# Stage 2 of an attention and two-layer feed-forward kernel: 24 chunks of 512 columns and one of 192 in place of 24 of 500 and one of 480

## The chip, the cores and the metric

The kernel runs on one core of one Trainium2 chip. The metric is the device time of one launch in microseconds; the kernel before took 963.13 us as the median of 3 runs (961.44 to 963.62). Engines are named as the profile names them: PE is TensorE's matmul, PEld its weight load, DVE is VectorE, ACT is ScalarE, POOL is GpSimd, SP is SyncE, which only issues DMAs here.

## What is computed

The reference chains an attention over 32 learned tokens with two feed-forward layers, for 12,480 tokens of 128 channels:

```
h = mab(I, x)                       # 32 inducing tokens attend to all 12480 tokens
x = mab(x, h)                       # every token attends to the 32 results
h = x @ w_in;  g = max(0.01 * h, h);            x = g @ w_out      # 128 -> 2048 -> 128
h = x @ w_in2; g = h / (1 + exp(-1.702 * h));   out = g @ w_out2   # 128 -> 2048 -> 128

mab(q, kv) = softmax(q @ kv.T / sqrt(128)) @ kv
```

Everything is fp32. The kernel multiplies in fp32r (rounded fp32), and keeps the precision by splitting both sides into a rounded part (`hi`) and a rest (`lo`): a product is then three matmuls, `w_lo * x_hi`, `w_hi * x_hi` and `w_hi * x_lo`.

## The kernel before, in words

**Layout.** Channels or hidden units lie on the 128 partitions and tokens along the columns. The 12,480 tokens are four quarters (`QUARTERS`) of 3,120 (`QTOK`).

**Stage 1** (until about 38 us) computes `h` for the 32 inducing tokens. It works on blocks of 120 tokens and doesn't depend on the numbers that the change touches.

**Stage 2** is one software pipeline over chunks. A chunk is a span of `SPAN` tokens of each quarter, so `4 * SPAN` columns: with `SPAN` = 125 there are `CHUNKS` = 25 of them, 24 with 500 columns and a last one, chunk 24, with the 120 tokens per quarter that are left, 480 columns (`span(c)`, `width(c)`). The hidden dimension of 2,048 is 16 tiles (`TILES`) of 128. For each chunk and tile PE does ten fp32r matmuls with the chunk's columns as the moving side, each with a weight tile of 128 by 128 of its own:

- L484, "h1": the first layer's hidden tile, from `g_stack` (the product of `w_in1` and `h`) and `a_stack` (the chunk's softmax weights)
- L464, L465, L467, "out1": the first layer's output, accumulated over the tiles
- L526, L527, L530, "in2": the second layer's hidden tile
- L506, L507, L509, "out2": the second layer's output, accumulated over the tiles

ACT turns h1 into `leaky` (L614; in the first iterations also `relu_hi`, L611 and L612), copies the first layer's output as `y_hi` (L624), and computes gelu twice for each tile, once in fp32 (L632) and once rounded (L633). DVE makes `relu_hi` (L801), `relu_lo` (L803), `y_lo` (L808) and `gelu_lo` (L814), and copies the output from PSUM (L821). The order is written out by hand in `iteration(i)`, p = 0 to 15: iteration i does h1 of chunk i, out1 three tiles later (`LAG_OUT1`), in2 of chunk i - 1 five tiles into the iteration (`LAG_IN2`) and out2 eight tiles into it (`LAG_OUT2`). So iteration 24 mixes chunk 24 (h1, out1) with chunk 23 (in2, out2), and iterations 25 and 26 drain the pipeline. in2 of a tile waits until ACT has emptied the PSUM bank of two tiles before; L509 of a tile waits for DVE's `gelu_lo`.

**Softmax weights.** For four chunks at a time (a group, `GROUPS2`) L428 computes a window of 512 columns per quarter of scores in iterations 2, 6, 10, 14, 18 and 22; DVE and ACT normalise them, and SP copies them with 16 DMAs for each chunk (L289) into `a_stack`, row by row. The last group's window is `TAIL` = 128 columns per quarter. The first two chunks have a way of their own (`first_scores` L434, `turn_first` L441), with tiles of `SPAN` partitions. SP also stores the output (L278); it lies in DRAM in blocks of 120 tokens, so a chunk is stored in pieces (`out_parts`).

Of the kernel before, what the change touches and what calls it, by code (L numbers as in the profile page):

```python
# [6 lines left out]
def attention_moe_kernel(nc, x_transposed, x_blocks, inducing_transposed, w_in1, w_in1_blocks,  # L7
# [7 lines left out]
    C, M = inducing_transposed.shape  # L15
    HIDDEN = w_in1.shape[1]
    QUARTERS = 128 // M
    BLOCKS, _, OUT_TOK = out_chunks.shape
    N = BLOCKS * OUT_TOK
    BLOCK = OUT_TOK // QUARTERS  # L20
    QTOK = N // QUARTERS

    SPAN = 125
    CHUNKS = -(-QTOK // SPAN)
    TOK = QUARTERS * SPAN
    TILES = HIDDEN // 128
    BANK = 512
    PIECES = HIDDEN // BANK
    SQUARE = 32
    SCALE = float(C) ** -0.5  # L30
    SLOPE = 0.01
    EPS = 1e-9
    assert QTOK == BLOCKS * BLOCK and SPAN - BLOCK == 5 and M * QUARTERS == 128 and C == 128 and M == SQUARE

# [2 lines left out]
    LAST = GROUPS - 1  # L39
    WIDE = GROUPS1[0][1] * BLOCK  # L40
    WINDOW = 512
    TAIL = 128
    GROUPS2 = [(g * 4 * SPAN, WINDOW) for g in range(LAST)] + [(QTOK - TAIL, TAIL)]
    assert (CHUNKS - 1) // 4 == LAST and 4 * SPAN <= WINDOW and (CHUNKS - 1) * SPAN >= QTOK - TAIL

# [19 lines left out]
    with ctx:  # L65
        def sb(name, shape, dtype, stack=ctx):
            return stack.enter_context(nc.sbuf_tensor(name, shape, dtype))
# [67 lines left out]
        h_t = sb("h_t", [128, 128], fp32)  # L135
        e0 = sb("e0", [SPAN, 128], fp32)
        a0 = sb("a0", [SPAN, 128], fp32)
# [737 lines left out]
```

How the kernel before makes its waits and increments, by code:

```python
        @block.sync  # L252
# [10 lines left out]
            load_x(3)  # L263
            load_x(4)
            sp.dma_start(w_out2_sb[:, :], w_out2).then_inc(w_out2_loaded, 16)
            load_x(5)
            load_x(6)
            sp.dma_start(w_in1_sb[:, :], w_in1).then_inc(w_in1_loaded, 16)
            for i in range(CHUNKS + 2):
                t = i - 2
                if exists(t):
                    sp.wait_ge(out_copied, t + 1)
                    out = out_sb[:, t % 2, 0:width(t)].rearrange("c (q n) -> c q n", q=QUARTERS)
                    for part in range(out_parts(t)):
                        b = t * SPAN // BLOCK + part
                        begin, end = max(t * SPAN, b * BLOCK), min(t * SPAN + span(t), (b + 1) * BLOCK)
                        sp.dma_start(out_chunks[b, :, :].rearrange("c (q n) -> c q n", q=QUARTERS)[:, :, begin - b * BLOCK:end - b * BLOCK],
                                     out[:, :, begin - t * SPAN:end - t * SPAN]).then_inc(out_stored[t % 2], 16)
                c = i + 1
                if c >= 2 and exists(c):
                    g = c // 4
                    first = c * SPAN - GROUPS2[g][0]
                    sp.wait_ge(stack_turned, 2 * (g + 1))
                    sp.wait_ge(h1_ready, (c - 1) * TILES)
                    for s in range(4):
                        for q in range(QUARTERS):
# [6 lines left out]
        @block.gpsimd  # L294
# [19 lines left out]
            pool.wait_ge(consts_ready, ALL_CONSTS)  # L314
            pool.wait_ge(w_out1_loaded, 16)
            for j in range(PIECES):
```

## Time and profile before

| | |
|---|---|
| median of 3 runs | 963.13 us (961.44 to 963.62) |
| the profiled execution, device time | 962.9 us |
| its span, first to last instruction of the program | 960.2 us |
| PE busy | 951.0 us (99%) |
| weight loads (PEld) busy | 779.4 us (81%) |
| DVE busy | 746.7 us (78%) |
| ACT busy | 680.0 us (71%) |
| mean granted clock of PE | 1.00 |

A row of the profile gives start, duration, engine, line and operation, with the tiles written and read and their shapes. Matmuls are pipelined: a record of 0.39 us overlaps the next one, which starts 0.22 us later. So what a matmul costs is the distance from its start to the next one's, called its pitch below, and not its duration.

### The profile page before, as it was taken

The numbers are of one execution on the slowest core, as the hardware profiler recorded it, in microseconds if no ns is written. First come the engines' busy times: TensorE is split into PE (matmuls) and PEld (weight loads), VectorE is DVE, ScalarE is ACT, GpSimd is POOL, SyncE is SP. The second block draws the span as 40 slices with busy tenths as digits, with TensorE's granted clock in tenths as the row PEclk, the third lists the DMA queues.
The fourth block names the chain that finished last, engine by engine and source line by source line (L and its number), as shares of the span: only waits on it lengthen the run. The fifth ranks groups of instructions, "written<-read, shape, count | busy, mean of one in ns | idle before, by whom it ended". The sixth has DMA issues, their size and how long they took to land.

```text
span 960.2 us, 12424 instructions
## 1 busy us (share of the span) xinstructions
PE 951.0 (99%) x4502; PEld 779.4 (81%) x4502; DVE 746.7 (78%) x1368; ACT 680.0 (71%) x1315; POOL 24.7 (3%) x43
## 2 busy tenths in 40 slices
PE   8999999999999999999999999999999999999998
PEld 6668788888888888888888788888888888888887
DVE  3679788877788777788777789777789877778764
ACT  4587686777686776686766686776686676686766
POOL 6400000000000000000000000000000000000000
PEclk9999999999999999999999999999999999999999
DMA  9200000000000000000000000000000001000000
GB/s 363 81 1 11 18 5 22 15 8 22 17 6 23 15 7 22 17 7 22 15 8 21 14 9 22 13 10 23 13 9 22 10 13 22 4 18 22 4 8 21
DMA packets 47676, 23.67 MB, mean 25 GB/s; under 512 B 43392, under 2 KB 47104, under 8 KB 47104
## 3 DMA queue, kind: packets, MB, share of 16 engines
q1 hardware_dynamic: 47184, 22.39, 8.3%
q8 instruction: 35, 0.57, 0.3%
q10 hardware_dynamic: 432, 0.51, 0.2%
q14 instruction: 25, 0.20, 0.1%
HBM read 10.60 MB, written 6.39 MB: 18 GB/s over the span
## 4 chain that ended last, share of the span: by engine, by line
PE 96%; ACT 2%; DVE 1%; DMA 0%; issue 0%; DVEq 0%; ACTq 0%
PE ps L506 9%; PE ps L526 9%; PE ps L509 9%; PE ps L507 9%; PE ps L530 9%; PE ps L527 9%; PE ps L467 9%; PE ps L465 9%; PE ps L464 9%; PE ps L484 9%; PE ps L344 1%; ACT leaky L612 1%; PE ps L428 1%; ACT relu_hi L611 1%; PE ps L354 1%; PE ps L375 1%
## 5 line engine op out<-in xcount | busy, mean ns | idle before, releaser
L632 ACT ACTIVATE gelu<-ps 128x500 f32<-128x500 f32 (+1 forms) x400 | 236.3, 591 | 249.1 <-PE ps L530 249.0
L814 DVE TENSOR_TENSOR gelu_lo<-gelu,gelu_hi 128x500 fp32r<-128x500 f32 (+1 forms) x400 | 271.0, 677 | 157.5 <-ACT gelu_hi L633 157.2
L803 DVE TENSOR_TENSOR relu_lo<-leaky,relu_hi 128x500 fp32r<-128x500 f32 (+1 forms) x400 | 271.1, 678 | 18.9 <-ACT leaky L612 5.7
L633 ACT ACTIVATE gelu_hi<-ps 128x500 fp32r<-128x500 f32 (+1 forms) x400 | 234.3, 586 | 0.0
L614 ACT ACTIVATE leaky<-ps 128x500 f32<-128x500 f32 (+1 forms) x379 | 226.7, 598 | 0.0
L801 DVE CAST relu_hi<-leaky 128x500 fp32r<-128x500 f32 (+1 forms) x379 | 155.8, 411 | 10.6 <-ACT leaky L614 10.6
L467 PE MATMUL ps<-relu_lo,w_out_hi 128*128 128x500 f32 (+1 forms) x400 | 155.7, 389 | 1.6 <-DVE relu_lo L803 1.5
L526 PE MATMUL ps<-y_hi,w_in_lo 128*128 128x500 f32 (+1 forms) x400 | 155.2, 388 | 0.4 <-ACT gelu_hi L633 0.4
L506 PE MATMUL ps<-gelu_hi,w_out_lo 128*128 128x500 f32 (+1 forms) x400 | 155.3, 388 | 0.0
L484 PE MATMUL ps<-a_stack,g_stack 128*128 128x500 f32 (+1 forms) x400 | 154.8, 387 | 0.0
L465 PE MATMUL ps<-relu_hi,w_out_hi 128*128 128x500 f32 (+1 forms) x400 | 154.7, 387 | 0.0
L509 PE MATMUL ps<-gelu_lo,w_out_hi 128*128 128x500 f32 (+1 forms) x400 | 154.7, 387 | 0.0
L464 PE MATMUL ps<-relu_hi,w_out_lo 128*128 128x500 f32 (+1 forms) x400 | 154.6, 387 | 0.0
L507 PE MATMUL ps<-gelu_hi,w_out_hi 128*128 128x500 f32 (+1 forms) x400 | 154.6, 386 | 0.0
L530 PE MATMUL ps<-y_lo,w_in_hi 128*128 128x500 f32 (+1 forms) x400 | 154.6, 386 | 0.0
L527 PE MATMUL ps<-y_hi,w_in_hi 128*128 128x500 f32 (+1 forms) x400 | 154.5, 386 | 0.0
L467 PEld LDWEIGHTS ps<-relu_lo,w_out_hi 128*128 128x128 f32 x400 | 75.1, 188 | 20.5 <-DVE relu_lo L803 6.5
L506 PEld LDWEIGHTS ps<-gelu_hi,w_out_lo 128*128 128x128 f32 x400 | 75.1, 188 | 18.8 <-ACT gelu_hi L633 4.6
L526 PEld LDWEIGHTS ps<-y_hi,w_in_lo 128*128 128x128 f32 x400 | 75.2, 188 | 16.5 <-ACT gelu_hi L633 2.2
L464 PEld LDWEIGHTS ps<-relu_hi,w_out_lo 128*128 128x128 f32 x400 | 75.1, 188 | 15.7 <-ACT relu_hi L611 1.1
L509 PEld LDWEIGHTS ps<-gelu_lo,w_out_hi 128*128 128x128 f32 x400 | 75.1, 188 | 15.1 <-DVE gelu_lo L814 0.4
L484 PEld LDWEIGHTS ps<-a_stack,g_stack 128*128 128x128 f32 x400 | 75.1, 188 | 15.0 <-ACT a_stack L591 0.6
(112 smaller groups left out, 596.8 us busy)
## 6 DMA issues: line engine op xcount, KB each, us to landing
x_t<-x_transposed SPq DMA_DIRECT2D x5, 960.0 KB, 14.2
a_stack<-hi_t SPq DMA_DIRECT2D x176, 15.6 KB, 1.8
a_stack<-lo_t SPq DMA_DIRECT2D x176, 15.6 KB, 1.8
w_out_sb<-w_out SPq DMA_DIRECT2D x2, 1024.0 KB, 12.4
w_in_sb<-w_in SPq DMA_DIRECT2D x2, 1024.0 KB, 13.6
out_chunks<-out_sb SPq DMA_DIRECT2D x3, 240.0 KB, 2.7
x_t<-x_transposed ACTq DMA_DIRECT2D x2, 240.0 KB, 4.2
x_t<-x_transposed SPq DMA_DIRECT2D x2, 240.0 KB, 3.9
```

Source lines behind the costliest of these rows:

```text
L464: nc.tensor.matmul(y, w_tile(w_out1_lo, f), relu_hi[:, f % DEPTH, 0:n], start=(f == 0), stop=False)
L465: nc.tensor.matmul(y, w_tile(w_out1_hi, f), relu_hi[:, f % DEPTH, 0:n], start=False, stop=False)
L467: last = nc.tensor.matmul(y, w_tile(w_out1_hi, f), relu_lo[:, f % DEPTH, 0:n], start=False, stop=(f == TILES - 1))
L484: nc.tensor.matmul(ps[:, h1_bank(n), 0:width(i)], w_tile(g_stack, p), a_stack[:, i % 2, 0:width(i)], start=True, stop=True).then_inc(h1_re ...
L506: nc.tensor.matmul(out, w_tile(w_out2_lo, f), gelu_hi[:, f % DEPTH, 0:n], start=(f == 0), stop=False)
L507: nc.tensor.matmul(out, w_tile(w_out2_hi, f), gelu_hi[:, f % DEPTH, 0:n], start=False, stop=False)
L509: last = nc.tensor.matmul(out, w_tile(w_out2_hi, f), gelu_lo[:, f % DEPTH, 0:n], start=False, stop=(f == TILES - 1))
L526: nc.tensor.matmul(h2, w_tile(w_in2_lo, f), y_hi[:, t % 2, 0:width(t)], start=True, stop=False)
L527: nc.tensor.matmul(h2, w_tile(w_in2_hi, f), y_hi[:, t % 2, 0:width(t)], start=False, stop=False)
L530: nc.tensor.matmul(h2, w_tile(w_in2_hi, f), y_lo[:, t % 2, 0:width(t)], start=False, stop=True).then_inc(h2_ready, 1)
L803: nc.vector.tensor_tensor(relu_lo[:, p % DEPTH, 0:w], leaky[:, p % DEPTH, 0:w], relu_hi[:, p % DEPTH, 0:w].bitcast(fp32), ALU.subtract).th ...
L814: nc.vector.tensor_tensor(gelu_lo[:, f % DEPTH, 0:w], gelu[:, f % DEPTH, 0:w], gelu_hi[:, f % DEPTH, 0:w].bitcast(fp32), ALU.subtract).the ...
```

## The change

`SPAN` goes from 125 to 128 and `TAIL` from 128 to 64; an assertion is loosened. There are still 25 chunks: 24 of 512 columns, and chunk 24 with the 48 tokens per quarter that are left, 192 columns.

```diff
-    SPAN = 125
+    SPAN = 128
...
-    assert QTOK == BLOCKS * BLOCK and SPAN - BLOCK == 5 and M * QUARTERS == 128 and C == 128 and M == SQUARE
+    assert QTOK == BLOCKS * BLOCK and SPAN <= 128 and M * QUARTERS == 128 and C == 128 and M == SQUARE
...
-    TAIL = 128
+    TAIL = 64
```

No instruction of PE, ACT or DVE is added, removed or moved in its order; their shapes change. On PE (4,046 rows in either kernel) one tile of iteration 24 stands like this before; the names are the program's tiles, then come output partitions by columns:

```order
3784 L484 MATMUL ps<-a_stack,g_stack 128x480
3785 L506 MATMUL ps<-gelu_hi,w_out_lo 128x500
3786 L507 MATMUL ps<-gelu_hi,w_out_hi 128x500
3787 L509 MATMUL ps<-gelu_lo,w_out_hi 128x500
3788 L526 MATMUL ps<-y_hi,w_in_lo 128x500
3789 L527 MATMUL ps<-y_hi,w_in_hi 128x500
3790 L530 MATMUL ps<-y_lo,w_in_hi 128x500
3791 L464 MATMUL ps<-relu_hi,w_out_lo 128x480
```

And after, at the same place of PE's order:

```order
3784 L484 MATMUL ps<-a_stack,g_stack 128x192
3785 L506 MATMUL ps<-gelu_hi,w_out_lo 128x512
3786 L507 MATMUL ps<-gelu_hi,w_out_hi 128x512
3787 L509 MATMUL ps<-gelu_lo,w_out_hi 128x512
3788 L526 MATMUL ps<-y_hi,w_in_lo 128x512
3789 L527 MATMUL ps<-y_hi,w_in_hi 128x512
3790 L530 MATMUL ps<-y_lo,w_in_hi 128x512
3791 L464 MATMUL ps<-relu_hi,w_out_lo 128x192
```

The order is the same; chunk 24's matmuls lose 288 columns each, all others gain 12. On SP, the end of the program before (loads of `a_stack` and stores of the output; rows, pieces, columns):

```order
99 L289 DMA a_stack<-hi_t 32x120 x8
100 L289 DMA a_stack<-lo_t 32x120 x8
101 L278 DMA out_chunks<-out_sb 512x1x10
102 L278 DMA out_chunks<-out_sb 512x1x115
103 L278 DMA out_chunks<-out_sb 512x1x5
104 L278 DMA out_chunks<-out_sb 512x1x120
105 L278 DMA out_chunks<-out_sb 128x480
```

And after:

```order
98 L289 DMA a_stack<-hi_t 32x48 x8
99 L289 DMA a_stack<-lo_t 32x48 x8
100 L278 DMA out_chunks<-out_sb 512x1x64 x2
101 L278 DMA out_chunks<-out_sb 512x1x56
102 L278 DMA out_chunks<-out_sb 512x1x72
103 L278 DMA out_chunks<-out_sb 512x1x48
```

The pieces of the output's stores are cut at other places, and the last one is 48 columns of 512 rows in place of 480 of 128.

## Rows read from the trace of the kernel before

**Rows 1.** The page, parts 1, 2 and 4: busy, granted clock, chain.

```profile
PE 951.0 (99%) x4502; PEld 779.4 (81%) x4502; DVE 746.7 (78%) x1368; ACT 680.0 (71%) x1315; POOL 24.7 (3%) x43
...
PEclk9999999999999999999999999999999999999999
...
PE 96%; ACT 2%; DVE 1%; DMA 0%; issue 0%; DVEq 0%; ACTq 0%
```

**Rows 2.** Groups by shape, PE: count | busy us, mean ns | idle before.

```profile
L484 PE MATMUL ps<-a_stack,g_stack 128*128 128x500 f32 x384 | 148.8, 388 | 0.0
...
L484 PE MATMUL ps<-a_stack,g_stack 128*128 128x480 f32 x16 | 6.0, 378 | 0.0
```

**Rows 3.** Timeline of PE near 320 us: start us, us, engine line operation.

```profile
319.97 0.39 PE L530 MATMUL ps<-y_lo,w_in_hi 128*128 128x500 f32 x1
...
322.21 0.39 PE L530 MATMUL ps<-y_lo,w_in_hi 128*128 128x500 f32 x1
```

**Rows 4.** Timeline of PE near 470 us.

```profile
469.66 0.39 PE L530 MATMUL ps<-y_lo,w_in_hi 128*128 128x500 f32 x1
...
471.93 0.39 PE L530 MATMUL ps<-y_lo,w_in_hi 128*128 128x500 f32 x1
```

**Rows 5.** Windows: stretch, length us, busy (x records); second, L428 alone (PE, PEld).

```profile
91.83:890.26 798.43, 798.43 (x3570) 1.00 0.06 15
...
91.83:890.26 798.43, 5.75 (x48) 0.94 (x48) 1.00 0.06 15
```

**Rows 6.** Timeline of all engines in iteration 25, near 943 us.

```profile
942.73 0.37 PE L530 MATMUL ps<-y_lo,w_in_hi 128*128 128x480 f32 x1
...
942.94 0.38 PE L506 MATMUL ps<-gelu_hi,w_out_lo 128*128 128x480 f32 x1
...
943.14 0.57 ACT L632 ACTIVATE gelu<-ps 128x480 f32<-128x480 f32 x1 [0.27 <-PE ps L530]
...
943.60 0.56 ACT L633 ACTIVATE gelu_hi<-ps 128x480 fp32r<-128x480 f32 x1
...
944.20 0.66 DVE L814 TENSOR_TENSOR gelu_lo<-gelu,gelu_hi 128x480 fp32r<-128x480 f32 x1 [0.64 <-ACT gelu_hi L633]
944.24 0.38 PE L506 MATMUL ps<-gelu_hi,w_out_lo 128*128 128x480 f32 x1
```

**Rows 7.** Timeline of the weight loads after a wait, near 61 us.

```profile
61.15 0.19 PEld L467 LDWEIGHTS ps<-relu_lo,w_out_hi 128*128 128x128 f32 x1 [0.44 <-DVE relu_lo L803]
61.26 0.19 PEld L484 LDWEIGHTS ps<-a_stack,g_stack 128*128 128x128 f32 x1
61.48 0.19 PEld L464 LDWEIGHTS ps<-relu_hi,w_out_lo 128*128 128x128 f32 x1
```

**Rows 8.** Timeline of the weight loads between 38 and 41 us, plain fp32.

```profile
38.71 0.95 PEld L434 LDWEIGHTS ps<-h_t,x_t 128*125 128x125 f32 x8 [0.57 <-DVE h_t L705]
39.58 0.30 PEld L418 LDWEIGHTS ps<-w_in_sb,h_t 128*128 128x128 f32 x2
40.12 0.19 PEld L418 LDWEIGHTS ps<-w_in_sb,h_t 128*128 128x128 f32 x1 [0.24 <-issue]
40.55 0.19 PEld L418 LDWEIGHTS ps<-w_in_sb,h_t 128*128 128x128 f32 x1 [0.24 <-issue]
```

**Rows 9.** Chain of waits between 44 and 73 us: start us, us, what.

```profile
48.97 0.31 ACT e L587
...
51.59 0.29 DVE a L735
...
63.31 0.48 ACT relu_hi L611
63.79 0.48 ACT leaky L612
```

**Rows 10.** Timeline of the last 6 us.

```profile
956.62 0.48 PE L509 MATMUL ps<-gelu_lo,w_out_hi 128*128 128x480 f32 x1
957.13 0.66 DVE L821 COPY out_sb<-ps 128x480 f32<-128x480 f32 x1 [0.57 <-PE ps L509]
957.82 0.35 SPq L278 DMA_DIRECT2D out_chunks<-out_sb  x1
```

**Rows 11.** DMA issues: tiles, queue, count, KB each, median us to landing.

```profile
a_stack<-hi_t SPq DMA_DIRECT2D x176, 15.6 KB, 1.8
```

## The prediction

> **What bounds the kernel now.** I read the page first. PE is busy for 99% of the span, it holds 96% of the chain that ended last, and its granted clock is full in every slice [rows 1]. Waits play a part only before 72.5 us, where ACT leads the chain [rows 9], and in the last two microseconds. So the question is what one matmul costs at its width, and it has to be read as a distance between starts, since the records overlap (388 ns long at 500 columns [rows 2], but a new one every 225).
>
> The pitch at 500 columns, from three places: near 320 us ten matmuls take 322.21 - 319.97 = 2.24 us, 224 ns each [rows 3]; near 470 us they take 471.93 - 469.66 = 2.27 us, 227 ns each [rows 4]. Whole chunks go at the one or the other level, about half of them at each. Over 22 chunks the mean is: 3,570 records in 798.43 us, less 48 of L428, which took 5.75 us and leave some 0.2 us of refilling each of the six times [rows 5], so (798.43 - 5.75 - 1.2) / 3,520 = 224.9; I take 225.0 ns. The pitch at 480 columns: from one L506 to the next there are six matmuls, 944.24 - 942.94 = 1.30 us, 216.7 ns each [rows 6]. The difference is 8.3 ns for 20 columns, 0.417 ns per column, one column per cycle of 2.4 GHz. What is left at either width is the same: 225.0 - 208.3 = 16.7 and 216.7 - 200.0 = 16.7 ns. So **pitch = columns / 2.4 + 16.7 ns** describes both widths that the trace has.
>
> **What the change does, part by part.** The columns add up to the same (24 x 500 + 480 = 24 x 512 + 192 = 12,480), and so do the matmuls (25 x 160 = 4,000). If the line above held at every width, nothing at all would change on PE. The two ends have to be looked at.
>
> *24 wide chunks.* 512 columns give 213.3 + 16.7 = 230.0 ns, 5.0 more than now. 24 chunks have 3,840 such matmuls; some 90 of them run before 72.5 us, where PE isn't the bound. 3,750 x 5.0 = **+18.8 us**. The bounds: the two levels of today are 1.7 ns above and below their mean, and a mean of 512-wide chunks that lies all on one of them gives 228.3 or 231.7, so +12.4 to +25.1 us. Further out, a width that were rounded up in steps could cost nothing for the 12 columns (a rival below).
>
> *The narrow chunk.* By the line, 192 columns give 80.0 + 16.7 = 96.7 ns. But each matmul has a weight load of its own, and now it must hide behind a much shorter matmul. What a load needs is seen twice. After a wait, the next fp32r load starts 61.26 - 61.15 = 0.11 us after the one before, as soon as the array has taken that one, while the one after it starts only with the next matmul, 0.22 us later [rows 7]. And the eight loads of L434, whose matmuls have only 32 columns, take 39.58 - 38.71 = 0.87 us, 108.8 ns each [rows 8]: there the loads are the bound. So the narrow matmuls go at the loads' pace, 109 ns, and 160 x (216.7 - 109) = **-17.2 us**. The bounds: 96.7 ns if the load hid wholly (-19.2 us); 109 + 16.7 = 126 ns if the constant came on top of the load (-14.5 us); 190 ns, the length of a whole load record [rows 7], if each load had to end before the next began (-4.3 us); and, far off, the pace of plain fp32, below. I take 109, from the row in which short matmuls were in fact limited by their loads.
>
> The Trainium skill says in "TensorE: Matmul & The Clock Gate", section "LDWEIGHTS (loading the stationary operand)", that a load takes its columns divided by 1.2 GHz, which is 106.7 ns for 128. The rows agree to 2 ns; by the page the narrow chunk would save 17.6 in place of 17.2 us. It is a rule against this change, since 16 x 10 loads stand idle behind 480 columns and bind at 192.
>
> *Who has to keep up.* In iteration 25 PE does six narrow matmuls per tile, 0.65 us. in2 of a tile waits for the bank of two tiles before, ten matmuls or 1.09 us from L530's start. At 480 columns ACT starts 943.14 - 942.73 = 0.41 us after L530 starts, and its two gelus are over 1.02 us later (0.46 from start to start and 0.56) [rows 6]. ACT takes 0.31 us for 125 columns [rows 9] and 0.57 for 480 [rows 6], 0.73 ns per column, so 192 columns take 0.21 us off each: 0.41 - 0.12 + 0.25 + 0.35 = 0.89 us, and with the usual 0.04 us to PE 0.93, under 1.09. DVE's `gelu_lo` (0.29 us at 125 columns [rows 9], 0.66 at 480 [rows 6], so 0.36 at 192) has until L509, fifteen matmuls or 1.64 us after L530, and ends at 1.33. The cover holds, with 0.16 us to spare at ACT; without it each 0.1 us missing there costs PE 0.1 us per two tiles, 0.8 us in all. In the wide chunks ACT's three and DVE's three operations per tile grow by 9 and 13 ns each while ten matmuls grow by 50, so both gain slack.
>
> *Before 72.5 us.* There ACT sets the pace, at 0.48 us per operation of 500 columns [rows 9], with about 50 of them. At 12 x 0.73 = 9 ns each that is **+0.5 us**. *The end.* After the last matmul's start come 0.48 us of it, 0.66 us of copy, and the store [rows 10]. 288 columns less are 0.12 us of matmul and 0.30 us of copy; the store's latency stays: **-0.4 us**. The last score window is half as wide: **-0.1 us**. *DMAs.* Their rows grow from 500 to 512 bytes; 16 for each chunk land in 1.8 us each [rows 11], an iteration of 36 us ahead of need. Nothing, as long as they land within that iteration.
>
> **Sum:** 18.8 - 17.2 + 0.5 - 0.4 - 0.1 = +1.6 us. The profiled execution took 962.9 us, 0.2 below the median of 963.13, so I forecast 963.1 + 1.6 = **964.7 us**. As the columns are conserved, the sum is little more than the loads' floor, 160 x (109 - 96.7) = 2.0 us.
>
> **The rivals.**
> *Narrow matmuls lose the single pass.* The trace has fp32r matmuls of 480 and 500 columns alone. All that are narrower are plain fp32, and those run otherwise: two records and two loads for each matmul (the four matmuls of L434 have eight loads), and at 512 columns 40.55 - 40.12 = 0.43 us for each record, two cycles per column [rows 8]. If below some width fp32r went like this, a 192-column matmul would cost 4 x 192 / 2.4 = 320 ns, and 326 with the 3 ns per record that 0.43 leaves above 512 x 2 / 2.4 = 427. In place of -17.2 us the narrow chunk would cost 160 x (326 - 216.7) = +17.5 us: 964.7 + 34.7 = **999 us**. For it speaks that the 16.7 ns show fp32r to be a mode with a price of its own, against it that the pitch between 500 and 480 follows the columns and nothing else. It would show in 160 matmuls at the very end of the program and nowhere else. The Trainium skill, "FP8 and Floating Point Precision", section "TensorE Precision Notes", says that true fp32 takes four passes; the rows agree (2 records of 2 cycles per column).
> *512 costs what 500 costs.* Two levels, 224 and 227 ns, and jumps between them speak for a pitch in steps. If 500 is rounded up to the step that holds 512, the +18.8 fall away: **946 us**. Against it: 480 and 500 differ by the full 20 columns.
> *Load and matmul don't overlap well when short.* 126 to 190 ns: 967 to 978 us. The L434 rows speak against it, though those are plain fp32.
>
> **How the numbers follow.** The forecast's case gets 0.45, with a range of its own from the pitch at 512 (228.3 to 231.7), 958 to 971: of it 0.11 is faster by over 0.2%, 0.12 within, 0.22 slower. The lost pass gets 0.33, as no row excludes it; the rounded width 0.13; the bad overlap 0.09; both of the slow rivals are wholly slower. Faster 0.24, same 0.12, slower 0.64, where 0.2% (1.9 us) is about what a measurement of this kernel can tell from no change. The range leaves out the rounded width and little else: 956 to 1003 us.
>
> **What would show it.** In the profile after: ten matmuls in 2.30 us in the middle of the span (2.24 to 2.27 for the rounded width); six in 0.65 us in iteration 25 (1.95 for the lost pass, with two records each or one stretched), in iteration 25 each load starting 109 ns after the last; DVE's and ACT's groups longer by 13 and 9 ns; no new wait of PE for ACT in the drain. Wrong would be made by a third level of the pitch at 512, or by a narrow pitch that no row here shows.

## The result, and the profile after

| | before | after |
|---|---|---|
| median of 6 runs | 963.17 us (959.89 to 964.96) | 955.32 us (953.39 to 956.55) |
| ratio, 95% interval | | 0.9903 (0.9883 to 0.9922) |
| profiled execution, device time | 962.9 us | 953.78 us |
| its span | 960.2 us | 951.7 us |
| first h1 of chunk 24 | 890.26 us | 898.05 us |
| from there to the end | 69.9 us | 53.65 us |

The kernel is faster by 1.0%. The forecast was 964.7 us, within 956 to 1003, and slower with a chance of 0.64. The time lies just under that range, and it moved the other way.

The page of the kernel after answers to [rows 1]: PE is still the bound, at the full clock.

```profile
PE 942.2 (99%) x4502; PEld 767.2 (81%) x4502; DVE 744.3 (78%) x1368; ACT 680.1 (71%) x1315; POOL 24.7 (3%) x43
...
PEclk9999999999999999999999999999999999999999
...
PE 96%; ACT 2%; DVE 1%; DMA 0%; issue 0%; DVEq 0%; ACTq 0%
```

Its groups by shape answer to [rows 2]. As ahead of the change, a record's length isn't its cost:

```profile
L484 PE MATMUL ps<-a_stack,g_stack 128*128 128x512 f32 x384 | 149.6, 390 | 0.0
...
L484 PE MATMUL ps<-a_stack,g_stack 128*128 128x192 f32 x16 | 4.3, 268 | 0.0
```

The windows of the kernel after (length, then busy us and records of PE, PEld, DVE, ACT and POOL, then clock, DMA share, GB/s) split the span: the 22 wide chunks that answer to [rows 5], then chunk 24 and the drain. The last line is PE alone over 21 of the wide chunks.

```profile
92.64:898.05 805.41, 805.41 (x3569) 660.83 (x3568) 651.03 (x1167) 582.35 (x1097) 0.00 (x0) 1.00 0.07 15
898.05:951.70 53.65, 50.60 (x302) 44.51 (x300) 31.75 (x76) 36.43 (x94) 0.00 (x0) 1.00 0.05 12
...
130.13:898.05 767.92, 767.92 (x3401) 1.00 0.07 15
```

The same two stretches of the kernel before, beside [rows 5]:

```profile
890.26:960.20 69.94, 66.84 (x302) 56.23 (x300) 44.14 (x76) 47.85 (x94) 0.00 (x0) 0.99 0.04 11
...
129.02:890.26 761.24, 761.24 (x3402) 1.00 0.07 15
```

So the wide part grew by 805.41 - 798.43 = 7.0 us, the fill ahead of it by 92.64 - 91.83 = 0.8, and the end shrank by 16.3: -8.5 us of span. The end has 3.05 us of idle PE, against 3.10 before: no wait was added there. Nearly all that missed is in the first number, which the forecast held at some +18.

The timeline of PE in the kernel after, at the places of [rows 3, 4] and in iteration 25 with the weight loads and ACT:

```profile
319.89 0.39 PE L484 MATMUL ps<-a_stack,g_stack 128*128 128x512 f32 x1
...
322.15 0.39 PE L484 MATMUL ps<-a_stack,g_stack 128*128 128x512 f32 x1
...
469.99 0.39 PE L530 MATMUL ps<-y_lo,w_in_hi 128*128 128x512 f32 x1
...
472.25 0.39 PE L530 MATMUL ps<-y_lo,w_in_hi 128*128 128x512 f32 x1
...
939.31 0.19 PEld L526 LDWEIGHTS ps<-y_hi,w_in_lo 128*128 128x128 f32 x1
...
939.42 0.19 PEld L527 LDWEIGHTS ps<-y_hi,w_in_hi 128*128 128x128 f32 x1
...
939.53 0.19 PEld L530 LDWEIGHTS ps<-y_lo,w_in_hi 128*128 128x128 f32 x1
939.62 0.27 PE L530 MATMUL ps<-y_lo,w_in_hi 128*128 128x192 f32 x1
...
939.93 0.33 ACT L632 ACTIVATE gelu<-ps 128x192 f32<-128x192 f32 x1
...
940.29 0.27 PE L530 MATMUL ps<-y_lo,w_in_hi 128*128 128x192 f32 x1
```

Ten wide matmuls take 2.26 us at either place, 226 to 227 ns each, where the forecast had 230. Every wide chunk reads the same. Six narrow ones take 940.29 - 939.62 = 0.67 us, 111 to 112 ns each with one record and one load, and the loads follow each other 0.11 us apart: the loads set that pace, as forecast. ACT starts 0.31 us after L530 starts.

### The profile page after: what moved, and what is told of

The parts are those of the page before. It is cut to its first block, busy times and chain, and to the rows that moved or that the text cites. A ratio compares the mean times of both kernels' runs of the same rounds, so it can differ in the third digit from the quotient of the medians.

```text
span 951.7 us, 12424 instructions
## 1 busy us (share of the span) xinstructions
PE 942.2 (99%) x4502; PEld 767.2 (81%) x4502; DVE 744.3 (78%) x1368; ACT 680.1 (71%) x1315; POOL 24.7 (3%) x43
## 4 chain that ended last, share of the span: by engine, by line
PE 96%; ACT 2%; DVE 1%; DMA 0%; issue 0%; DVEq 0%; ACTq 0%
PE ps L506 10%; PE ps L526 9%; PE ps L509 9%; PE ps L507 9%; PE ps L527 9%; PE ps L530 9%; PE ps L467 9%; PE ps L465 9%; PE ps L464 9%; PE ps L484 9%; PE ps L344 1%; ACT leaky L612 1%; PE ps L428 1%; ACT relu_hi L611 1%; PE ps L354 1%; PE ps L375 1%
## 5 line engine op out<-in xcount | busy, mean ns | idle before, releaser
L632 ACT ACTIVATE gelu<-ps 128x512 f32<-128x512 f32 (+1 forms) x400 | 236.2, 591 | 241.0 <-PE ps L530 239.4
L814 DVE TENSOR_TENSOR gelu_lo<-gelu,gelu_hi 128x512 fp32r<-128x512 f32 (+1 forms) x400 | 270.6, 677 | 151.0 <-ACT gelu_hi L633 150.7
L803 DVE TENSOR_TENSOR relu_lo<-leaky,relu_hi 128x512 fp32r<-128x512 f32 (+1 forms) x400 | 271.4, 679 | 19.1 <-ACT leaky L612 6.0
L633 ACT ACTIVATE gelu_hi<-ps 128x512 fp32r<-128x512 f32 (+1 forms) x400 | 234.4, 586 | 0.0
L614 ACT ACTIVATE leaky<-ps 128x512 f32<-128x512 f32 (+1 forms) x379 | 226.8, 598 | 0.0
L801 DVE CAST relu_hi<-leaky 128x512 fp32r<-128x512 f32 (+1 forms) x379 | 155.2, 409 | 10.5 <-ACT leaky L614 10.5
L467 PE MATMUL ps<-relu_lo,w_out_hi 128*128 128x512 f32 (+1 forms) x400 | 155.2, 388 | 1.5 <-DVE relu_lo L803 1.5
L506 PE MATMUL ps<-gelu_hi,w_out_lo 128*128 128x512 f32 (+1 forms) x400 | 155.1, 388 | 0.0
L526 PE MATMUL ps<-y_hi,w_in_lo 128*128 128x512 f32 (+1 forms) x400 | 154.4, 386 | 0.5 <-ACT gelu_hi L633 0.5
L509 PE MATMUL ps<-gelu_lo,w_out_hi 128*128 128x512 f32 (+1 forms) x400 | 154.0, 385 | 0.0
L527 PE MATMUL ps<-y_hi,w_in_hi 128*128 128x512 f32 (+1 forms) x400 | 153.9, 385 | 0.0
L530 PE MATMUL ps<-y_lo,w_in_hi 128*128 128x512 f32 (+1 forms) x400 | 153.8, 385 | 0.0
L526 PEld LDWEIGHTS ps<-y_hi,w_in_lo 128*128 128x128 f32 x400 | 75.1, 188 | 17.3 <-ACT gelu_hi L633 2.3
L464 PEld LDWEIGHTS ps<-relu_hi,w_out_lo 128*128 128x128 f32 x400 | 75.1, 188 | 16.7 <-ACT relu_hi L611 1.1
L465 PEld LDWEIGHTS ps<-relu_hi,w_out_hi 128*128 128x128 f32 x400 | 75.1, 188 | 15.6
```

The lines of the kernel that those rows point to most:

```text
L464: nc.tensor.matmul(y, w_tile(w_out1_lo, f), relu_hi[:, f % DEPTH, 0:n], start=(f == 0), stop=False)
L465: nc.tensor.matmul(y, w_tile(w_out1_hi, f), relu_hi[:, f % DEPTH, 0:n], start=False, stop=False)
L467: last = nc.tensor.matmul(y, w_tile(w_out1_hi, f), relu_lo[:, f % DEPTH, 0:n], start=False, stop=(f == TILES - 1))
L506: nc.tensor.matmul(out, w_tile(w_out2_lo, f), gelu_hi[:, f % DEPTH, 0:n], start=(f == 0), stop=False)
L509: last = nc.tensor.matmul(out, w_tile(w_out2_hi, f), gelu_lo[:, f % DEPTH, 0:n], start=False, stop=(f == TILES - 1))
L526: nc.tensor.matmul(h2, w_tile(w_in2_lo, f), y_hi[:, t % 2, 0:width(t)], start=True, stop=False)
```

## The experiments

Theories at the start: **A**, the pitch goes in steps of some 16 columns, so that 512 costs what 500 costs; **B**, it follows the columns, with a constant that is not quite the same at each width. From the repeats of both kernels came **C**: 512 always has 226.7 ns, while 500 has two levels, 223.3 and 226.7, given to its chunks anew in each run.

Several runs compute other widths than a chunk has tokens, by a table; what such a run leaves out or adds is named with it.

```diff
+        WIDTHS = {2: 508, 3: 508, 4: 504, ...}
...
         def width(c):
-            return QUARTERS * span(c)
+            return WIDTHS.get(c, QUARTERS * span(c))
```

**Eleven widths (w_fine).** The kernel after with pairs of chunks at 508, 504, 500, 496, 492, 488, 480, 472, 464, 448 and 384 columns; the columns beyond are left out.

> The changed kernel with the columns that all engines compute in a chunk cut down in pairs of chunks: chunks 2 and 3 at 508, then 504, 500, 496, 492, 488, 480, 472, 464, 448 and 384 (the columns over that are left out of the computation). In odd iterations all ten matmuls of a tile have the same width, so the distance between two h1 matmuls, divided by ten, is the pitch at that width. Theory A (time goes in steps of 16 columns, so that 500 and 512 cost the same): 508, 504 and 500 all at 226.7 ns, 496 and less about 6.7 ns lower for each 16 columns. Theory B (one cycle per column plus 16.7 ns, and only the full 512 is cheaper, as it is a round width): 508 at 228.4, 504 at 226.7, 500 at 225.0, 496 at 223.3, 480 at 216.7, 448 at 203.3, 384 at 176.7 ns.

It took 914.89 us. All ten matmuls of a tile have one width only in the second half of every other iteration, so the pitch is read there: over 7 tiles at 508, over 6 at 496 and at 480 in the timeline of PE.

```profile
150.64 0.39 PE L486 MATMUL ps<-a_stack,g_stack 128*128 128x508 f32 x1
...
166.57 0.39 PE L486 MATMUL ps<-a_stack,g_stack 128*128 128x508 f32 x1
...
370.83 0.38 PE L486 MATMUL ps<-a_stack,g_stack 128*128 128x496 f32 x1
...
384.03 0.38 PE L486 MATMUL ps<-a_stack,g_stack 128*128 128x496 f32 x1
```

| columns | 512 | 508 | 504 | 500 | 496 | 492 | 488 | 480 | 472 | 464 | 448 | 384 |
|---|---|---|---|---|---|---|---|---|---|---|---|---|
| pitch, ns | 226.7 | 227.6 | 226.7 | 223.3 | 220.0 | 222.2 | 220.0 | 216.7 | 213.3 | 208.9 | 202.7 | 173.3 |
| over columns / 2.4 | 13.3 | 15.9 | 16.7 | 15.0 | 13.3 | 17.2 | 16.7 | 16.7 | 16.6 | 15.6 | 16.0 | 13.3 |

(The 512 is the kernel after.) The last row is the surplus: what the pitch has over one column per cycle of 2.4 GHz. Steps of 16 would give 492, 488 and 496 one pitch and 480 the same as 472; they don't. A falls as a rule. But the constant isn't one: it is 13.3 ns at some widths and up to 17 at others, and 508 costs more than 512.

One pattern can be seen, though no run tests it: eight of the twelve pitches are whole multiples of 3.33 ns, 8 cycles of 2.4 GHz, and so are the two levels of 500, 223.3 and 226.7, which are neighbours on that grid. 508, 492, 464 and 448 are not on it.

**Eleven coarse widths (w_coarse).** The same with 416 down to 128 columns, to see the narrow end.

> The same with 416, 352, 320, 288, 272, 256, 240, 224, 208, 160 and 128 columns in pairs of chunks 2 to 23 (the other columns are left out). Both theories: the pitch falls with the width to the loads' floor at 109 to 113 ns, which is reached near 220 columns; theory A with a constant of 13.3 ns at multiples of 32 (320 at 146.7, 256 at 120.0), theory B with 16.7 ns (320 at 150.0, 256 at 123.3). The rival of the prediction, that fp32r loses its single pass when narrow, has fallen for 192 columns; were there such a width at all, the pitch would jump to four cycles per column.

It took 794.5 us. The cleanest readings are 186.7 ns at 416, 120.0 at 256 (13.3 over columns / 2.4 both times) and 111.7 at 224, where the loads take over. In most iterations PE waited once for a DMA (timeline) and its clock dipped behind that; from 628 us on it stayed low (page, and windows at 603, 620 and 640 us):

```profile
445.05 0.57 PE L486 MATMUL ps<-a_stack,g_stack 128*128 128x240 f32 x1 [4.26 <-DMA a_stack<-lo_t]
```

```profile
PEclk9999999999999989999899889898998855555557
```

```profile
603.00:606.00 3.00, 2.86 (x13) 2.86 (x14) 0.95 (x3) 1.07 (x4) 0.00 (x0) 0.50 0.00 0
...
620.00:628.00 8.00, 3.18 (x29) 3.02 (x28) 2.94 (x10) 2.46 (x10) 0.00 (x0) 0.98 0.10 25
...
640.00:730.00 90.00, 90.00 (x430) 89.71 (x429) 38.07 (x143) 35.24 (x131) 0.00 (x0) 0.50 0.08 17
```

The 16 copies of a chunk's `a_stack` leave SP at 0.59 us each, some 10 us a chunk, and an iteration of narrow matmuls leaves them too little time. At 1.2 GHz a record takes 90.00 / 430 = 209 ns (a few short ones of L428 are among them; from h1 to h1 it is 213 ns per matmul), nearly twice the loads' floor. The expected 109 to 113 ns held down to 160 columns, 111 to 112 ns in chunk 20, until the clock fell; behind that they missed.

**500 columns computed in the new cut (cols500b).** Chunks 2 to 23 of the kernel after at 500 columns: 12 columns of each are left out.

> The changed kernel with its layout, DMAs and narrow last chunk, but with 500 of the 512 columns computed in chunks 2 to 23 (12 are left out). Theory A (steps of 16 columns, 500 costs what 512 costs): within 1 us of the changed kernel's 955.3 us, if the level near 224 ns doesn't come back. Theory B (one cycle per column and a constant of 16.7 ns, 512 alone being cheaper with 13.3): pitch 225.0 against 226.7 ns, 3520 x 1.7 = 6.0 us faster, 949 us.

948.64 us (945.97 to 948.89), ratio to before 0.984 (0.9826 to 0.9854): 6.7 us under the kernel after's 955.32, and 5.4 under the 954.05 of its repeat (below). The last 12 columns cost that much over 3,520 matmuls, 1.5 to 1.9 ns each. A would have it at nothing, the forecast's line at 5.0 ns, 17.6 us.

**The narrow chunk alone (narrow_alone).** The kernel before with chunk 24 computed at 192 columns (288 left out).

> The kernel before (500 columns), with 192 of 480 columns computed in the last chunk alone (288 are left out). By the forecast's term for the narrow chunk: 160 x (216.7 - 109) + 0.4 = 17.6 us faster than before, 945.5 us. If load and matmul overlapped badly (126 ns or more), at most 14.9 us faster, over 948 us.

946.38 us (946.02 to 947.21), ratio 0.9829 (0.9788 to 0.987), so -17.1 us. The window of chunk 24 and the drain:

```profile
890.91:944.00 53.09, 50.30 (x302) 44.56 (x300) 31.39 (x76) 36.00 (x94) 0.00 (x0) 1.00 0.06 15
```

53.1 us in place of 69.9. The second term of the forecast, with its end, stands alone and at its size.

**The wide chunks alone (wide_alone).** The kernel before with all of chunks 0 to 23 computed at 512 columns, the added 12 being zeros.

> The kernel before (chunks of 500 columns, the last of 480), with all engines computing 512 columns in chunks 0 to 23: the 12 columns more are zeros of a_stack that nobody stores, so only the wide part of the change is made. By the forecast's term, 5.0 ns for 3750 matmuls and 0.5 us before 72.5 us: 19 us slower than before, 982 us. Theory C (at 512 columns the pitch locks at 226.7 ns in every chunk, while at 500 it is 223.3 or 226.7 by chunk): 3750 x (226.7 - 225.0) + 1 = 7 us slower, 970 us, and with narrow_alone's -17 it adds up to the changed kernel's -8 to -10.

971.04 us (970.53 to 973.19), ratio 1.0074 (1.0049 to 1.0098), so +7.0 us, 4.7 to 9.4 by the ratio's interval; the forecast's term of 19 is outside. Its window, PE alone, and its timeline near 470 us:

```profile
129.72:898.32 768.60, 768.44 (x3401) 1.00 0.06 15
```

```profile
469.69 0.39 PE L530 MATMUL ps<-y_hi,w_in_lo 128*128 128x512 f32 x1
...
471.95 0.39 PE L530 MATMUL ps<-y_hi,w_in_lo 128*128 128x512 f32 x1
```

The same 2.26 us for ten as in the kernel after. The two halves of the change add up: -17.1 + 7.0 = -10.1 us, where the kernel after, run again beside the second of them, stands at -10.0 (next).

**Both kernels again (before_again, after_again),** unchanged.

> The kernel before once more, with a profile of its own. Theory C: the level of the pitch at 500 columns is chosen anew at each insertion of L428 (iterations 2, 6, 10, 14, 18, 22), so other chunks than in the first profile go at 226.7 in place of 223.3 ns; its span differs by 36.27 - 35.73 = 0.54 us for each chunk that changed its level. If the level belonged to the chunk's place in the program, the same chunks would go slow again.

> The changed kernel once more, on the same chip as the others of this call. Every chunk of 512 columns at 226.7 ns again (both theories), 8 to 10 us faster than before; and its times spread less than those of the kernel before, as its pitch has one level.

The kernel after: 954.05 us (953.89 to 954.47), ratio 0.9893 (0.987 to 0.9915), beside 964.01 us for before, whose 17 runs go from 959.97 to 967.87. In this series the new kernel varies by 0.6 us, the old one by 8. But the first six runs of the new one spread over 3.2 us (953.39 to 956.55), so its one level doesn't by itself make its times alike. The timeline of the repeat of before (964.41 us), at the places of [rows 3, 4]:

```profile
319.70 0.39 PE L464 MATMUL ps<-relu_hi,w_out_lo 128*128 128x500 f32 x1
...
321.97 0.39 PE L464 MATMUL ps<-relu_hi,w_out_lo 128*128 128x500 f32 x1
...
469.70 0.39 PE L530 MATMUL ps<-y_lo,w_in_hi 128*128 128x500 f32 x1
...
471.93 0.39 PE L530 MATMUL ps<-y_lo,w_in_hi 128*128 128x500 f32 x1
```

2.27 us near 320 and 2.23 near 470 us: the opposite of [rows 3, 4], in the same program. So the level isn't a property of the chunk. Over chunks 2 to 23 it changes 13 times in the two traces: 9 times where L428 is put in, which the expectation had for all of them, twice where the next L526 starts 0.33 us before L527, in the first tile of the iteration behind L428's (278.9 and 424.8 us), and twice, near 165 us in the first trace and 312 us in this one, at no interruption that the profile shows. The windows of PE over 21 chunks give the size of the step to 512. The first profile of before has 761.24 us there, its repeat

```profile
129.07:892.15 763.08, 763.08 (x3402) 1.00 0.07 15
```

and the kernel after 767.92: 6.7 or 4.8 us over 3,360 matmuls, 2.0 or 1.4 ns each.

**The narrow chunk first (narrow_first).** The chunk of 192 columns becomes chunk 0, where PE waits anyway.

```diff
+    def start(c):
+        return 0 if c == 0 else NARROW + (c - 1) * SPAN
...
-            return min(SPAN, QTOK - c * SPAN)
+            return NARROW if c == 0 else SPAN
```

> The changed kernel with the narrow chunk put first: chunk 0 has the 192 columns, chunks 1 to 24 have 512 (TAIL is 128 again). Iteration 0 is bound by ACT's two operations per tile (0.49 us each at 512 columns), and PE stands waiting for some 8 us of the first 30 us of stage 2. With 192 columns ACT's two take 0.45 us per tile, as long as PE's four loads (4 x 111 ns), so most of PE's waiting goes: up to 8 us, less 0.5 us for the last copy and matmul that are wide again: 949 us, 6 us faster than the changed kernel. If the preparation of the weights or of chunk 2's a_stack rows is what ends last then, it is less, down to nothing.

963.36 us (962.04 to 965.1), ratio 0.9996 (0.9979 to 1.0013): the whole gain is gone, and the expectation missed by 14 us. Its windows, the fill, what follows it, and the end:

```profile
43.61:84.07 40.46, 35.54 (x201) 27.79 (x199) 31.82 (x77) 28.26 (x82) 0.00 (x0) 0.96 0.03 7
...
84.40:87.00 2.60, 2.60 (x11) 2.29 (x10) 1.48 (x3) 1.15 (x3) 0.00 (x0) 0.50 0.00 0
...
887.20:960.40 73.20, 68.75 (x302) 56.24 (x300) 45.82 (x76) 49.61 (x94) 0.00 (x0) 0.98 0.05 11
```

and its timeline where the fill ends:

```profile
84.07 0.55 PE L489 MATMUL ps<-a_stack,g_stack 128*128 128x512 f32 x1 [3.36 <-DMA a_stack<-lo_t]
```

The fill is 40.5 us, where the kernel after takes 92.64 - 44.03 = 48.6: 8 us won. The end loses 73.2 - 53.65 = 19.5, of which 160 x (226.7 - 111) = 18.5 are the narrow matmuls that it no longer has. The stretch between them is 2.3 us shorter (887.20 - 84.07 = 803.13 against 805.41). The expectation had put the end's loss at 0.5 us, as if the fill gave the narrow matmuls' 18.5 us back in full; it doesn't, since ACT and the copies of `a_stack` hold it up, and PE waits 3.36 us for one of these at its end.

**Two middling chunks (two_narrow).** 23 chunks of 512, then 384 and 320 columns, in place of 24 of 512 and one of 192.

```diff
-    TAIL = 64
+    TAIL = 96
+    SPANS = [128] * 23 + [96, 80]
```

> The changed kernel with the 704 columns of its last two chunks cut as 384 and 320 in place of 512 and 192 (23 chunks of 512 columns; TAIL is 96). By the pitches measured alone: 512 and 192 take 226.7 + 111.3 = 338 ns, 384 and 320 take 173.4 + 146.9 = 320.3 ns, so 160 x 17.7 = 2.8 us less, and 0.2 us more for the last copy: 2.6 us faster than the changed kernel (954.05 us in the last runs), 951.5 us. If the loads' floor weren't what the narrow chunk pays, the time stays.

951.8 us (951.7 to 952.12), ratio 0.9878 (0.9861 to 0.9894). It leaves nothing out and is the fastest version found that computes the whole: its slowest run is 1.8 us below the fastest of the kernel after's repeat (953.89) and 1.3 below the fastest of its first series (953.39), though the two ratios' intervals overlap. The pitches of the matmuls alone (below) say the same: 160 x (226.7 + 111.5) = 54.1 us against 160 x (173.4 + 146.8) = 51.2 us. Neither chunk is short enough for the loads to bind.

**Matmuls with nobody else at work (alone_fine, alone_forms, alone_levels).** Three kernels add, behind the last chunk of the kernel after, rows of fp32r matmuls to which nothing is attached; their results are not used.

```diff
+            def alone(w, n, out_bank=lambda k: 0, cols=128):
+                for k in range(n):
+                    nc.tensor.matmul(ps[0:cols, out_bank(k), 0:w], g_stack[:, (k % 16) * 128:(k % 16) * 128 + cols],
+                                     a_stack[:, 1, 0:w], start=True, stop=True)
```

> The changed kernel, followed on PE by rows of 40 fp32r matmuls that wait for nobody, all other engines being done: a_stack against the 16 weight tiles of g_stack in turn, at 35 widths from 512 down to 64 columns. This is the pitch alone, by width. Theory A (steps): equal pitches within each 16 columns, 512 and 498 both 226.7 ns. Theory B: pitch = columns / 2.4 + 16.7 ns everywhere, with exceptions of 13.3 ns at round widths: 510 at 229.2, 508 at 228.4, 504 at 226.7, 500 at 225.0, 496 at 220 or 223.3, 480 at 213.3 or 216.7, 448 at 200.0 to 203.3, and the loads' floor at 107 to 113 ns from 224 down.

Its timeline (a row merges N matmuls; the pitch is its length, less one record, over N - 1; a record is 0.39 us at 512 columns and 0.27 at 192 in the timelines above):

```profile
953.17 5.60 PE L540 MATMUL ps<-a_stack,g_stack 128*128 128x512 f32 x24
...
968.13 8.82 PE L540 MATMUL ps<-a_stack,g_stack 128*128 128x508 f32 x38
...
1004.58 8.55 PE L540 MATMUL ps<-a_stack,g_stack 128*128 128x500 f32 x37
...
1022.48 8.65 PE L540 MATMUL ps<-a_stack,g_stack 128*128 128x496 f32 x38
...
1058.26 8.53 PE L540 MATMUL ps<-a_stack,g_stack 128*128 128x488 f32 x37
...
1093.41 8.40 PE L540 MATMUL ps<-a_stack,g_stack 128*128 128x480 f32 x38
...
1166.75 6.58 PE L540 MATMUL ps<-a_stack,g_stack 128*128 128x384 f32 x37
...
1179.92 5.74 PE L540 MATMUL ps<-a_stack,g_stack 128*128 128x320 f32 x38
...
1191.03 4.72 PE L540 MATMUL ps<-a_stack,g_stack 128*128 128x256 f32 x38
...
1200.38 4.30 PE L540 MATMUL ps<-a_stack,g_stack 128*128 128x192 f32 x37
```

226.5 ns at 512, 227.8 at 508, 226.7 at 500, 216.8 at 480, 173.4 at 384, 146.8 at 320, 120.0 at 256, 111.9 at 192 and also at 224 and 160. At the widths of the change (512, 500, 480, 192) these are pitches that the kernels have too, so they belong to PE itself, and no other engine's traffic makes them.

At other widths that isn't so. 496 and 488, both at 220.0 ns in w_fine, go at 223.2 and 226.1 here, and 448, there at 202.7, at 206.5; what makes these differ is open. And close to 512 the row is nearly what A expected: in their second halves the rows of 510, 506, 504, 500 and 498 columns lie within 0.3 ns of 512's 226.7; only 508 (227.8) and 502 (223.1) don't.

> The same with other forms behind the changed kernel: (1) the kernel's turns among four PSUM banks (three, one, three, three), 80 matmuls at each of 512, 508, 504, 500, 496, 492, 488, 480, 448, 384 and 192 columns; (2) one bank, but weight tiles of 64 and then 32 columns in place of 128, at 512, 508, 500, 480 and 192; (3) plain fp32 at 512, 508, 500, 496, 480 and 384. If the constant of 13 to 18 ns comes from the weight load, it falls with the tile's columns in (2), and the floor at 192 falls to 82 to 97 ns; if it belongs to fp32r's streaming, it stays. Plain fp32 keeps 2.3 to 3 ns per record at every width in either theory, without steps. If the banks set it, (1) differs from a single bank.

This one turns through the PSUM banks as the kernel does, narrows the weight tile, and ends with plain fp32:

```profile
951.76 16.26 PE L540 MATMUL ps<-a_stack,g_stack 128*128 128x512 f32 x71
...
1004.68 17.58 PE L540 MATMUL ps<-a_stack,g_stack 128*128 128x500 f32 x78
...
1167.97 3.44 PE L540 MATMUL ps<-a_stack,g_stack 128*64 128x192 f32 x37
...
1224.63 13.79 PE L553 MATMUL ps<-x_t,fold 128*128 128x508 f32 x32
```

226.7 ns at 512, 223.2 at 500: the lower level occurs with PE alone too. With a weight tile of 64 columns 192 moving ones cost 88 ns, so the floor of 111 is the load's. The surplus at wide matmuls is not: 512 columns cost 230 ns with a weight tile of 64 columns and 231 to 232 with one of 32, no less than with 128. Plain fp32 has 425.8 ns per record at 508, two cycles per column and 2.5 ns; at 500 it has 419.2. At the six widths tried it has no levels and no 13 ns.

> The changed kernel, followed on PE by ten rounds of: four plain fp32 matmuls as in L428 (their width goes from 512 to 476 columns round by round), 60 fp32r matmuls of 500 columns, the same four, 60 of 512 columns, all other engines being done. Theory C: what comes before only sets the level, so at 500 some rounds go at 223.3 and others at 226.7 ns, and at 512 all at 226.7 once the first ten or so are past. If the levels came from the other engines' traffic, every round at 500 is alike.

Ten rounds of 4 fp32 matmuls, 60 at 500 and, behind 4 more, 60 at 512. By C the 500 should have changed its level from round to round; it didn't, and that expectation missed:

```profile
966.55 13.90 PE L547 MATMUL ps<-a_stack,g_stack 128*128 128x512 f32 x60
...
981.37 13.87 PE L547 MATMUL ps<-a_stack,g_stack 128*128 128x500 f32 x60
```

Every round has these lengths; once settled, behind the first dozen matmuls, either width goes at 226.7. That 500 goes at 226.7 or at 223.3, and 512 at 226.7 alone (with 128 weight columns), is shown by all runs; what picks the level at 500 stays open.

## Why the prediction was wrong, by its own steps

- *PE is the bound.* Right: 99% busy and 96% of the chain in both kernels, [rows 1] and the page after.
- *"24 wide chunks: 3,750 x 5.0 = +18.8 us".* **This step failed**, and it alone turned the sign. The mechanism was right (each wide matmul costs more), the size was not: wide_alone has the whole term with the fill at +7.0 us, cols500b has 5.4 to 6.7, and the traces of the kernel after and the two of before have 1.4 to 2.0 ns per matmul in place of 5.0. 3,750 x 1.7 = +6.4 us, from 226.7 - 225.0 = 1.7.
- *"pitch = columns / 2.4 + 16.7 ns".* The cause of it. Two widths were read, 480 and 500, and happened to have the same constant, 16.7; at 512 it is 13.3. For 500 the 16.7 was moreover a mean of two levels, 15.0 and 18.3, and no matmul had it.
- *The bounds "228.3 to 231.7".* They took the spread between today's levels and moved it along the line, and so were bounds of the mean, not of the line. The prediction named "a third level of the pitch at 512" as what would make it wrong, but gave it no width. A lower bound taken without the line, that 512 costs no less than the 225.0 of 500, would have reached down to +0 for this term and to 946 us for the time, and the range would have held the result. The rounded width stood there, at 0.13, and was the one case that the range left out.
- *"160 x (216.7 - 109) = -17.2 us".* Right in size and reason: 111 to 112 ns makes it 160 x (216.7 - 111.5) = -16.8, narrow_alone measured 17.1 with the end's 0.4 in it. Rows of loads that are themselves the bound [rows 8] priced an fp32r shape that the trace did not have. The Trainium skill's rule ("TensorE: Matmul & The Clock Gate", section "LDWEIGHTS (loading the stationary operand)"), columns over 1.2 GHz, gives 106.7 ns; the measured 111 to 112 is 5 ns above it.
- *The small terms.* The fill took +0.8 for +0.5. In the last rows after, the copy fell from 0.66 [rows 10] to 0.36 us:

```profile
948.30 0.35 PE L509 MATMUL ps<-gelu_lo,w_out_hi 128*128 128x192 f32 x1
948.69 0.36 DVE L821 COPY out_sb<-ps 128x192 f32<-128x192 f32 x1 [0.45 <-PE ps L509]
```

- *Who has to keep up.* Right: ACT and DVE put no new wait before PE in the drain. In the wide chunks ACT's gelus grew from 591 and 587 to 601 and 597 ns, DVE's `gelu_lo` from 678 to 690: 10 and 12 ns for the 9 and 13 that were worked out.
- *The rivals.* The lost single pass (0.33) fell: one record at 192 columns, at 160 and 128 as well. Bad overlap (0.09) fell with it: 111, not 126 to 190 ns. The rounded width (0.13), 946 us, was as far off as the forecast, for the result lies midway. It was half right: 500's upper level equals 512 (and with PE alone most widths from 498 up do), but its lower level makes the 1.7 ns, and steps of 16 are no rule below.

With the measured sizes the same sum reads 6.4 - 16.8 + 0.8 - 0.4 - 0.1 = -10.1 us, or 953 us; measured are -7.9 us at first and -10.0 in the repeat. The Trainium skill has a second rule, in "TensorE: Matmul & The Clock Gate", section "Back-to-back issue gap": an isolated matmul costs its columns over 2.4 GHz and 2.5 ns more, 215.8 at 512. The plain fp32 records, at two cycles per column, show just that surplus of 2.5 ns; the fp32r matmuls, 226.7, do not.

## What to carry to other kernels

A line through two widths is no price at a third: where a sum multiplies a few nanoseconds by thousands of matmuls, the constant at the new width is the term to bound, and by its own kind of doubt, not by the spread at the old one. Where PE is the bound, a recut that conserves columns and matmuls is decided by the constant per matmul and the loads' floor; of the two cuts of the remainder that were tried, the one whose chunks both stay above that floor won (384 + 320 beat 512 + 192 by some 2 us). And a short chunk saves PE's time only where PE is the bound: put first, in the fill, it gave back all that the change had won.

## What the runs showed of the hardware that was not expected

- An fp32r matmul's pitch, with 128 weight columns, lies 12 to 23 ns above its columns over 2.4 GHz. The surplus depends on the width (13.3 at 512, 416, 384 and 256, 12 at 288, 15 to 17 at many others) and at some widths on the run: 500 has two levels 3.4 ns apart that change places between runs of one program, 488 goes at 220.0 in w_fine and at 226.1 alone. 512 has one level in every run. The old kernel's wider spread fits that, as far as it goes. Why is open.
- Below 256 columns fp32r keeps its single pass (one record at 192, 160 and 128). The floor is the weight load's: 111 to 112 ns with 128 weight columns; with 64, matmuls of 192 columns go at 88.
- The granted clock fell to 0.50, 1.2 GHz, mostly behind long waits of PE: in narrow_first at 84.4 us, behind the wait of 3.36 us, and in w_coarse at 600 us, within one of 5.87 us, as in most of its iterations from 163 us on. Both times it was back at 1.00 within 7 us. In w_coarse it fell once more at 628 us, behind a stretch in which PE had been busy for 3.2 of 8 us, and stayed at 0.50 until 781 us, though PE was busy without a gap from 640 to 730. A long wait isn't the only way there: in narrow_first it was at 0.51 over 57 to 60 us, with PE busy for 6.4 of the 7 us before, and in alone_fine it fell at 1215.7 us in an unbroken row of matmuls of 64 columns, whose pitch went from 112 to 213 ns. The kernel after, with its one short chunk at the end, kept 1.00.
